# Attention and two MLPs on one core: smaller first chunks, two partial sums in place of four, a scale folded into another

### What is the reference?

```python
# q, k, v: [1, 6016, 256] float32; the MLPs: 256 -> 2048 -> 256 on 6016 tokens
qn = q / (norm(q, axis=1) + 1e-06)          # the norm runs over the 6016 tokens
kn = k / (norm(k, axis=1) + 1e-06)
s = kn.transpose(0, 2, 1) @ qn / tau        # [256, 256]
s = s - s.max(-1)
a = exp(s); a /= a.sum(-1) + 1e-09
x = v @ a                                   # [6016, 256]
h = x @ w_in;  x = (h * clip(h + 3, 0, 6) / 6) @ w_out
h = x @ w2_in; out = (relu(h) ** 2) @ w2_out
```

### What does the change do?

The rows come in 16 chunks, the first of one row, the last four of two, two, two and one. k's first five chunks go through ScalarE's queue, and x is loaded behind the seventh chunk. The squares are added into two row places: a chunk of four takes two adds for q and two for k, the last two-row chunk goes from there into `acc`, the last single row is added to `acc` itself, and the large add that brought the four places together is gone. The sums' matmul stands in front of row 44. The factor -tau is multiplied into k's norms before the reciprocal, so that the separate multiplication behind it goes. On ScalarE the square root and the exponential's table come ahead of the conversion of w_in's second quarter. Seven warm-up matmuls in place of eight stand at the start.

```diff
...
 AX_X = mybir.AxisListType.X
 TB = 502
-QK_CHUNKS = [2, 2] + [4] * 10 + [2, 1]
-ACT_CHUNKS = 4
+QK_CHUNKS = [1, 1, 2] + [4] * 9 + [2, 2, 2, 1]
+ACT_CHUNKS = 5
 FIRST_CHUNKS = 2
-X_AFTER = 4
+X_AFTER = 6
 SQ = 4
-SUMS_AT = 43
-WARM_START, WARM_SOFTMAX, WARM_TURN = 8, 7, 3
+SUMS_AT = 44
+WARM_START, WARM_SOFTMAX, WARM_TURN = 7, 7, 3
...
     with ExitStack() as ctx:
         def sb(name, shape, dt):
...
         ident = sb("ident", [P, P], F32)
         tau_sb = sb("tau_sb", [P, 1], F32)
         rtau = sb("rtau", [P, 1], F32)
-        kscale = sb("kscale", [P, CT], F32)
         top = sb("top", [P, CT], F32)
         row = sb("row", [P, CT], F32)
         warm = sb("warm", [P, 1], F32)
...
                 sq_groups.append((r, n, c))
             r += n
         NSQ = len(sq_groups)
+        adds_before = [0]
+        for _, n, _ in sq_groups:
+            adds_before.append(adds_before[-1] + 2 * -(-n // 2))
         block = ctx.enter_context(nc.Block())
...
                 act.wait_ge(qk_in[c], 32)
                 for i, src in enumerate((q_sb, k_sb)):
                     if n >= 2:
-                        act.wait_ge(summed, 2 * (n - 2) + i + 1)
+                        act.wait_ge(summed, adds_before[n - 1] - 1 + i)
                     nc.scalar.activation(sq[:, n % 2, 0:cnt, i, :], src[:, r:r + cnt, :], ACT.Square).then_inc(squares, 1)
                 if c == X_AFTER:
                     for b in (B11, B21, B22, T1):
...
             high_wi(0)
             high_wi(2)
-            high_wi(1)
             act.wait_ge(sums_done, 1)
             nc.scalar.activation(norms[:, :], ps[:, QS, 0:C + CT], ACT.Sqrt).then_inc(roots, 1)
             nc.scalar.activation(warm[:, :], ones[:, 0:1], ACT.Exp)
+            high_wi(1)
             high_wi(3)
             for m in range(CT):
...
             dve.wait_ge(first_squares, 1)
             for n, (r, cnt, c) in enumerate(sq_groups):
-                for i in range(2):
-                    cols = slice(i * C, (i + 1) * C)
-                    at = ps[:, SUM + 2:SUM + 4, cols] if n == NSQ - 2 else ps[:, SUM:SUM + cnt, cols]
-                    dve.wait_ge(squares, 2 * n + i + 1)
-                    if n >= 1:
-                        dve.wait_ge(summed, 2 * (n - 1) + i + 1)
-                    nc.vector.tensor_tensor(acc[:, :, cols] if n == NSQ - 2 else at, at, sq[:, n % 2, 0:cnt, i, :],
-                                            ALU.add).then_inc(summed, 1)
-            dve.wait_ge(summed, 2 * NSQ)
-            link(nc.vector.tensor_tensor(acc[:, :, :], ps[:, SUM:SUM + 2, :], acc[:, :, :], ALU.add))
+                for r0 in range(0, cnt, 2):
+                    for i in range(2):
+                        at = adds_before[n] + r0 + i
+                        cols = slice(i * C, (i + 1) * C)
+                        if r0 == 0:
+                            dve.wait_ge(squares, 2 * n + i + 1)
+                        if at >= 2:
+                            dve.wait_ge(summed, at - 1)
+                        if n == NSQ - 1:
+                            ins = nc.vector.tensor_tensor(acc[:, 0, cols], acc[:, 0, cols], sq[:, n % 2, 0, i, :], ALU.add)
+                        else:
+                            two = ps[:, SUM:SUM + 2, cols]
+                            ins = nc.vector.tensor_tensor(acc[:, :, cols] if n == NSQ - 2 else two, two,
+                                                          sq[:, n % 2, r0:r0 + 2, i, :], ALU.add)
+                        ins.then_inc(summed, 1)
+            dve.wait_ge(summed, adds_before[NSQ])
             nc.vector.tensor_tensor(acc[:, 0, :], acc[:, 0, :], acc[:, 1, :], ALU.add).then_inc(folded, 1)
             dve.wait_ge(wi_hi_ready, 1)
             low(wi_lo[:, :, 0:512], wi_raw[:, :, 0:512], wi_hi[0][:, :, :]).then_inc(wi_split[0], 1)
             dve.wait_ge(tau_in, 16)
-            link(nc.vector.reciprocal(rtau[:, :], tau_sb[:, :]))
-            link(nc.vector.tensor_scalar(rtau[:, :], rtau[:, :], -1.0, None, ALU.mult))
+            link(nc.vector.tensor_scalar(rtau[:, :], tau_sb[:, :], -1.0, None, ALU.mult))
             dve.wait_ge(roots, 1)
-            link(nc.vector.tensor_scalar(norms[:, :], norms[:, :], 1e-6, None, ALU.add))
-            link(nc.vector.reciprocal(norms[:, :], norms[:, :]))
-            nc.vector.tensor_scalar(kscale[:, :], norms[:, C:C + CT], rtau[:, :], None, ALU.mult).then_inc(kscale_ready, 1)
+            nc.vector.tensor_scalar(norms[:, 0:C], norms[:, 0:C], 1e-6, None, ALU.add)
+            link(nc.vector.tensor_scalar(norms[:, C:C + CT], norms[:, C:C + CT], 1e-6, rtau[:, :], ALU.add, ALU.mult))
+            nc.vector.reciprocal(norms[:, :], norms[:, :]).then_inc(kscale_ready, 1)
             dve.wait_ge(kscale_ready, 1)
             for m in range(CT):
                 dve.wait_ge(scores_done, m + 1)
                 link(nc.vector.scalar_tensor_tensor(out=s_sb[:, m, :], in0=ps[:, SC + m, 0:C],
-                                                    scalar=kscale[:, m:m + 1], in1=norms[:, 0:C],
+                                                    scalar=norms[:, C + m:C + m + 1], in1=norms[:, 0:C],
                                                     op0=ALU.mult, op1=ALU.mult))
                 nc.vector.tensor_reduce(top[:, m:m + 1], s_sb[:, m, :], AX_X, ALU.min).then_inc(bias_ready, 1)
```

More of the change, by code:

```diff
@@ L48, in attention_mlp_mlp @@
     FH = F // 2
-    assert sum(QK_CHUNKS) == RG and sum(QK_CHUNKS[:FIRST_CHUNKS]) == SQ and CT == 2 and v.shape[0] == NBLK and NBLK % 2 == 0 and NWI == 4 and PAIRS == 8
+    assert sum(QK_CHUNKS) == RG and sum(QK_CHUNKS[:FIRST_CHUNKS]) == 2 and CT == 2 and v.shape[0] == NBLK and NBLK % 2 == 0 and NWI == 4 and PAIRS == 8
     with ExitStack() as ctx:
@@ L260, in attention_mlp_mlp @@
         NSQ = len(sq_groups)
-        assert max(QK_CHUNKS) <= SQ == 4 and QK_CHUNKS[-2] == 2
+        assert max(QK_CHUNKS) <= SQ == 4 and QK_CHUNKS[-2:] == [2, 1]
+        adds_before = [0]
+        for _, n, _ in sq_groups:
+            adds_before.append(adds_before[-1] + 2 * -(-n // 2))
         block = ctx.enter_context(nc.Block())
```

### What does the profiler show before the change?

The page is one execution under the profiler, slowest core; times in us unless marked ns, Lnnn a source line. Parts: engine busy times, 40 slices in busy tenths (PEclk is TensorE's granted clock), DMA queues, the critical chain, the costliest instruction groups (busy, mean ns, idle before and its releaser), DMA issues.

```text
span 1057.4 us, 12506 instructions
## 1 busy us (share of the span) xinstructions
PE 1044.5 (99%) x4602; PEld 861.0 (81%) x4602; DVE 898.9 (85%) x1456; ACT 545.6 (52%) x924; POOL 50.7 (5%) x65
## 2 busy tenths in 40 slices
PE   9999899999999999999999999999999999999998
PEld 8878678888888888888888888888888888888886
DVE  4889898989898898988889889888888888888785
ACT  6766565656656565666554344434434334344333
POOL 3221210000000000000000000000000000000000
PEclk9999999999999999999999999999999999999999
DMA  9600020220221231214434002002002002000000
GB/s 366 269 20 20 20 89 20 105 85 40 95 92 43 74 104 50 75 60 164 134 126 168 1 1 78 0 1 78 1 1 79 1 1 79 1 1 23 17 1 40
DMA packets 30157, 69.26 MB, mean 66 GB/s; under 512 B 2960, under 2 KB 11408, under 8 KB 30096
## 3 DMA queue, kind: packets, MB, share of 16 engines
q1 hardware_dynamic: 29520, 66.89, 17.8%
q10 hardware_dynamic: 576, 1.57, 0.4%
HBM read 44.58 MB, written 23.87 MB: 65 GB/s over the span
## 4 chain that ended last, share of the span: by engine, by line
PE 73%; DVE 18%; ACT 3%; SPq 2%; DMA 2%; issue 1%; DVEq 0%; ACTq 0%
PE ps L495 24%; PE ps L497 24%; PE ps L496 24%; DVE g_lo L811 5%; DVE u L928 4%; DMA k_sb<-in_k 2%; DVE h L999 2%; DVE u L997 1%; DVE x_lo L811 1%; DVE h L1000 1%; ACT g_hi L742 1%; SPq L336 1%; DVE h L962 1%; ACT x_hi L629 1%; DVE u L972 1%
## 5 line engine op out<-in xcount | busy, mean ns | idle before, releaser
L742 ACT ACTIVATE g_hi<-u 128x502 fp32r<-128x502 f32 x384 | 240.1, 625 | 383.9 <-DVE u L935 192.8
L495 PE MATMUL ps<-g_hi,wo_hi 128*128 128x502 f32 x768 | 298.9, 389 | 1.2 <-DVE g_lo L811 1.2
L497 PE MATMUL ps<-g_hi,wo_lo 128*128 128x502 f32 x768 | 298.6, 389 | 0.0
L496 PE MATMUL ps<-g_lo,wo_hi 128*128 128x502 f32 x768 | 298.5, 389 | 0.0
L811 DVE TENSOR_TENSOR g_lo<-u,g_hi 128x502 fp32r<-128x502 f32 x384 | 264.0, 687 | 10.1 <-ACT g_hi L742 10.0
L495 PE MATMUL ps<-x_hi,w_hi 128*128 128x502 f32 x672 | 263.4, 392 | 5.6 <-DVE h L999 4.8
L496 PE MATMUL ps<-x_lo,w_hi 128*128 128x502 f32 x672 | 261.3, 389 | 0.0
L497 PE MATMUL ps<-x_hi,w_lo 128*128 128x502 f32 x672 | 261.2, 389 | 0.0
L495 PEld LDWEIGHTS ps<-g_hi,wo_hi 128*128 128x128 f32 x768 | 144.3, 188 | 32.4 <-DVE g_lo L811 2.5
L497 PEld LDWEIGHTS ps<-g_hi,wo_lo 128*128 128x128 f32 x768 | 144.3, 188 | 29.8
L496 PEld LDWEIGHTS ps<-g_lo,wo_hi 128*128 128x128 f32 x768 | 144.3, 188 | 29.6
(11 more groups left out here) (98 smaller groups left out, 670.5 us busy)
## 6 DMA issues: line engine op xcount, KB each, us to landing
x_raw<-in_v SPq DMA_DIRECT2D x12, 502.0 KB, 5.2
y_dram<-y_sb SPq DMA_DIRECT2D x12, 502.0 KB, 2.9
x_raw<-y_dram SPq DMA_DIRECT2D x12, 502.0 KB, 4.0
out_y<-y_sb SPq DMA_DIRECT2D x12, 502.0 KB, 2.8
q_sb<-in_q SPq DMA_DIRECT2D x10, 512.0 KB, 14.4
k_sb<-in_k SPq DMA_DIRECT2D x8, 512.0 KB, 16.1
wo_raw<-in_w_out SPq DMA_DIRECT2D x16, 256.0 KB, 2.7
w_dram<-w_hi SPq DMA_DIRECT2D x8, 448.0 KB, 3.9
```

Source lines behind the costliest of these rows:

```text
L495: nc.tensor.matmul(dst, w_hi, m_hi, start=first, stop=False, skip_group_check=True)
L496: nc.tensor.matmul(dst, w_hi, m_lo, start=False, stop=False, skip_group_check=True)
L497: return nc.tensor.matmul(dst, w_lo, m_hi, start=False, stop=final, skip_group_check=True)
L742: nc.scalar.activation(g_hi[i][:, :], u[:, i, 0:TB], ACT.Copy).then_inc(g_hi_ready[i], 1)
```

### How fast was the old version?

| what | value |
|---|---|
| time, median of 3 runs | 1058.43 us (1058.29 to 1058.55) |
| the profiled execution | 1059.26 us, its span 1057.4 us |
| TensorE busy | 1044.5 us, 99% of the span |
| VectorE busy | 898.9 us, 85% |
| ScalarE busy | 545.6 us, 52% |
| granted TensorE clock, mean | 1.00 |

### What happened to the run time?

Change in run time: +0.2%.

The changed kernel took 1060.38 us (median of 17 runs, 1059.78 to 1061.64), the kernel before, in 17 runs beside it, 1058.44 us (1057.95 to 1058.77). The ratio is 1.002, with a 95% interval of 1.0013 to 1.0027: 1.94 us slower, at the edge of the 0.2% within which the prediction had put it and outside the predicted range.

What follows compares the result with a forecast made beforehand. It took TensorE as the limit in the first 50 us: rows 4 to 7 unchanged at 9.1 us, 0.2 us lost at the first exponential, perhaps regained by the earlier start, everything behind unchanged; 1058.4 us, between 1057.3 and 1059.3.

Steps and rivals of the forecast that it cites:

- The step that failed: At the loads of rows 4 to 7: same bytes through the same two queues, so they come at 9.1 us again.
- The early start: At TensorE's first row: one-row chunks let it begin perhaps half a microsecond earlier, which turns into a longer wait.
- The risk: At the start: one-row pieces move less efficiently, rows 4 to 7 land 0.6 us later, 1059.3 us; slower 0.03.
- The base: Times of the kernel before: rows 4 to 7 from 9.14 us, TensorE's wait at the sums' matmul 0.29 us.
- The late scale: Before the first exponential: scores at 47.37 us, k's scale at about 47.8 us; 0.2 us lost at the exponential.
- the saved wait: At the sums' matmul: TensorE's 0.29 us wait goes, so one row later costs 0.59 us, not 0.88 us.
- x later: At the first loads: x moves back but already stood behind rows 4 to 7, expected at 9.1 us again.

### Why was the prediction wrong?

The main cause of the slowdown is the cut of the first four rows of q and k into chunks of one, one and two rows in place of two and two. With that cut alone in the kernel before, the time was 1060.09 us against 1058.17 us, 1.92 us lost; the whole change lost 1.94 us; and the whole change without that cut took 1058.21 us, 0.04 us from the kernel before.

- **The step that failed** was: rows 4 to 7 need the same bytes through the same two queues, so they land at 9.1 us again. They start at 10.49 us in the changed kernel, and at 10.76 and 10.95 us in the two other kernels with chunks of one, one and two. In the five kernels with two loads a queue for the first four rows they start at 8.61, 8.78, 8.85, 9.14 and 9.48 us. The means, 10.73 and 8.97 us, differ by 1.8 us, about the loss. The bytes are the same, but not the rate: from 4 to 7 us the loads moved 229 to 321 GB/s in the three kernels, and 402 to 419 GB/s in the five.
- **Why it counts in full.** From rows 4 to 7 on TensorE has no gap in the changed kernel until the scores are complete, at 0.88 us a row, and the work behind hangs on the scores. The matmuls behind the scores start 38.1 us after rows 4 to 7 there (at 48.60 us), and just as long after them with the first four rows back in two loads (8.61 to 46.71 us). What is lost before row 4 is never caught up.
- **The early start was right and worth nothing.** The first row came at 4.14 us in place of 4.89 us, and the gain turned into waits for k of 0.72 and 0.55 us. The prediction had said that it would become a longer wait; it had not seen that the small loads also push back what comes after them.
- **The risk was named but mis-sized.** The slower side was given as 0.6 us of late landing through less efficient one-row pieces; no row gave that 0.6. The lateness is about 1.8 us, and most of it is not due to the pieces: with two rows a load, cut into 1 KB pieces, the kernel took 1058.34 us, and the loads moved 376 GB/s from 3.5 to 5 us, against 392 to 403 GB/s in three kernels with 2 KB pieces. The Trainium skill, "DMA: Bandwidth & Descriptors", section "Specifications", gives 512 B as the least size for full rate; that run comes close to agreeing, at 1 KB, with 376 against 392 GB/s.
- **The base was off, in two terms.** The sum took 9.14 us as the usual landing and 0.29 us as the usual wait in front of the sums' matmul, a wait that the change would save, both from one traced execution. That execution took 1059.26 us, more than any of the 17 timed runs of the same kernel (1057.95 to 1058.77). In the four other traces with sums in four places the sums are ready 0.16 to 0.63 us before TensorE gets to them, so there was nothing to save.
- **The late scale was right in kind.** VectorE scales the scores by the reciprocals of the norms, and the prediction had these ready about 0.4 us behind the scores, with the sums' matmul one row later, and 0.2 us lost by it after the saved wait. In the changed kernel the reciprocal ended at 48.83 us, and the scores were scaled right behind it. With the sums back at row 43 and the old order on ScalarE, VectorE waited 0.49 us for TensorE before scaling, and the first exponential came 0.41 us sooner after rows 4 to 7; the time was 1059.74 us, about 0.4 us of the loss, though the intervals overlap. It is not the main cause: the changed kernel with two-row chunks keeps the late scale (39.33 us from rows 4 to 7 to the exponential) and loses 0.04 us, with an interval of about -0.6 to 1.4 us, in which 0.4 us cannot be told.
- **x later** was expected to do nothing to the first rows. Alone, it gave 1057.68 us, ratio 0.9997 (0.9987 to 1.0007): no difference that can be told.

What stays open is why the loads sag. In the trace of the changed kernel the DMA engines are busy 0.87 of the time from 3.5 to 4.5 us and 0.76 from 5.5 to 6.5 us, so part of it is that they have nothing to move; from 4.5 to 5.5 us they are fully busy at 322 GB/s. One reading is that the two one-row loads on each queue, 512 KB together, are through before the third load flows. The trace does not bear it out as it stands: the third load, the one in 2 KB pieces, moves its first piece on SyncE's queue at 3.42 us, while that queue's one-row pieces move until 3.73 us. But its 256 KB are spread out to 7.33 us, where the load of the same size that stands second in the kernel before took from 3.75 to 5.44 us. Nor is the later issue enough by itself: the loads of a queue are issued 0.47 us apart, a quarter of the loss. The Trainium skill, "DMA: Bandwidth & Descriptors", section "Rules for kernel authors", advises coalescing many small transfers into one large one; these runs agree, with 1.92 us for one more load on each queue, though the loads are of 128 KB and more, and one and three rows in place of two and two made no difference that can be told.

### What carries over to other kernels?

Where the start of a kernel is bound by loads that stream in behind each other, a smaller first chunk is judged not by when the first piece lands but by when the engine's work becomes continuous: here the first row came 0.75 us earlier and the continuous part, by the means of the traces, 1.8 us later. If an early first piece is wanted, keep the number of loads and make the next one larger: one and three rows brought the first row at 4.36 us, with a time of 1058.58 us against 1057.98 us, neither a gain nor a loss that can be told. And take the landing and the waits that a sum rests on from more than one execution, or ask first whether the traced one is typical of the timed ones.

### What did the runs show of the hardware?

Issuing loads was slower too in the stretch in which the loads sag, from 3.5 to 5.5 us. In the changed kernel SyncE's issues of a k chunk and of tau, from its timeline, 0 to 8 us (start, length):

```profile
3.54 0.95 SPq L341 DMA_DIRECT2D k_sb<-in_k  x1
4.54 0.95 SPq L344 DMA_DIRECT2D tau_sb<-in_tau  x1
```

The same two in the kernel before:

```profile
3.28 0.48 SPq L338 DMA_DIRECT2D k_sb<-in_k  x1
3.80 0.46 SPq L341 DMA_DIRECT2D tau_sb<-in_tau  x1
```

They took 0.95 us each, against 0.48 and 0.46 us. Which held back the other, the transfers or the issuing, is not shown; but these issues cannot have made rows 4 to 7 late, since the loads of those rows had been issued by 2.6 us. And the size of the contiguous pieces mattered little at 1 KB: the same bytes flowed at 376 GB/s in 1 KB pieces and at 392 GB/s in 2 KB pieces from 3.5 to 5 us, while loads half as large, one more to a queue, flowed at 229 to 321 GB/s from 4 to 7 us, against 402 to 419 GB/s with two loads.
